# Attention, routed experts and a two-layer network: three scatters per group, a new order of the last products and of ScalarE's first block

**Profile.** How to read it: one execution, slowest core, us unless ns; L and a number is a source line. 1 busy time by engine, 2 the same in 40 slices (tenths; PEclk the granted TensorE clock), 3 DMA queues, 4 the chain that set the end, 5 groups by cost and what they waited for, 6 DMA issues and landing times.

```text
span 646.3 us, 12930 instructions
## 1 busy us (share of the span) xinstructions
PE 623.3 (96%) x4947; PEld 560.6 (87%) x4952; DVE 416.7 (64%) x1152; ACT 308.0 (48%) x716; POOL 196.4 (30%) x214
## 2 busy tenths in 40 slices
PE   7899999989999999999999999999999999999995
PEld 4788898759989888899999888999988989999994
DVE  8688887887566979854659798439577520035551
ACT  5877774411132664532236554322466542346652
POOL 5988870010101343121113331201233420123322
PEclk9899999797999999999999999999999999999998
DMA  7477754525260134027102510370017610000001
GB/s 256 148 261 262 262 196 164 181 92 196 93 243 1 66 120 150 2 76 258 51 2 85 196 56 2 123 259 2 2 66 249 245 45 17 1 1 1 2 0 49
DMA packets 31284, 72.36 MB, mean 112 GB/s; under 512 B 2940, under 2 KB 3000, under 8 KB 31224
## 3 DMA queue, kind: packets, MB, share of 16 engines
q1 hardware_dynamic: 27232, 60.69, 26.8%
q0 software_dynamic: 2048, 6.29, 3.2%
q10 hardware_dynamic: 1944, 4.56, 2.0%
HBM read 65.22 MB, written 6.32 MB: 111 GB/s over the span
## 4 chain that ended last, share of the span: by engine, by line
PE 77%; DVE 2%; ACT 1%; issue 1%; POOL 0%; POOLq 0%; ACTq 0%; DVEq 0%
PE bank L1604 21%; PE bank L1593 20%; PE bank L1502 14%; PE bank L1511 13%; PE bank L1389 3%; PE bank L1480 1%; PE bank L1458 1%; PE bank L1415 1%; DVE beats L941 0%; PE bank L1230 0%; PE bank L1442 0%; POOL out L626 0%; ACT g_neg L795 0%; ACT wi_hi L741 0%; DVE g L1212 0%
## 5 line engine op out<-in xcount | busy, mean ns | idle before, releaser
L603 POOL TENSOR_TENSOR wi_lo<-w_in,wi_hi 128x512 fp32r<-128x512 f32 x64 | 85.8, 1343 | 278.9 <-ACT wi_hi L741 278.9
L941 DVE TENSOR_SCALAR beats<-rank_row,key 128x512 bf16<-128x512 f32 (+11 forms) x144 | 91.6, 655 | 15.3 <-PE bank L1391 15.2
L1604 PE MATMUL bank<-wo_hi,g_lo 128*128 128x512 f32 x192 | 76.0, 396 | 0.0
L1604 PE MATMUL bank<-wo_lo,g_hi 128*128 128x512 f32 x192 | 75.7, 394 | 0.0
L1604 PE MATMUL bank<-wo_hi,g_hi 128*128 128x512 f32 x192 | 75.5, 393 | 0.0
L1212 DVE SCALAR_TENSOR_TENSOR g<-bank,g_neg 128x384 f32<-128x384 f32 x64 | 35.5, 555 | 57.4 <-ACT g_neg L795 57.2
L793 ACT ACTIVATE g_neg<-bank 128x384 f32<-128x384 f32 x64 | 31.4, 491 | 79.6 <-PE bank L1593 79.6
L1593 PE MATMUL bank<-y_hi,wi_hi 128*128 128x384 f32 x256 | 58.3, 349 | 1.3 <-DVE g L1212 1.3
L665 ACT ACTIVATE prob<-neg_s,neg_max 128x260 f32<-128x260 f32 x96 | 49.1, 512 | 18.9 <-DVE neg_max L852 17.6
L767 ACT ACTIVATE h_t<-bank 128x192 f32<-128x192 f32 x64 | 21.3, 332 | 76.4 <-PE bank L1502 76.4
L1593 PE MATMUL bank<-y_hi,wi_lo 128*128 128x384 f32 x256 | 55.3, 337 | 0.0
(11 more groups left out here) (178 smaller groups left out, 1363.3 us busy)
## 6 DMA issues: line engine op xcount, KB each, us to landing
w_a<-moe_w SPq DMA_DIRECT2D x8, 1024.0 KB, 5.1
w_a<-moe_w SPq DMA_DIRECT2D x4, 2048.0 KB, 10.3
w_b<-moe_w SPq DMA_DIRECT2D x8, 1024.0 KB, 5.2
w_b<-moe_w SPq DMA_DIRECT2D x4, 2048.0 KB, 10.2
k_raw<-k_t SPq DMA_DIRECT2D x11, 512.0 KB, 4.9
q_raw<-q_t SPq DMA_DIRECT2D x11, 512.0 KB, 4.0
w_in<-moe_w_in SPq DMA_DIRECT2D x8, 512.0 KB, 5.3
w_out<-moe_w_out SPq DMA_DIRECT2D x8, 512.0 KB, 5.2
```

The source lines that it names most:

```text
L603: nc.gpsimd.tensor_tensor(out=wi_lo[:, f % 2, :, :], in0=w_in[:, :, f * P:(f + 1) * P], in1=wi_hi[:, f % 2, :, :].bitcast(F32), op=ALU.sub ...
L941: return nc.vector.tensor_scalar(out=beats[:, c % 3, lo:hi], in0=rank_row[:, lo:hi], scalar1=key[:, c:c + 1], scalar2=None, op0=op)
L1604: last = nc.tensor.matmul(DOWN_BANK[t][:, :], a[:, f % 3, t * P:(t + 1) * P], w[:, f % 2, :], start=(f == 0 and n == 0), stop=(f == FC - 1 ...
```

**Starting point.**

| what | value |
|---|---|
| time, median of 3 | 646.5 us (645.95 to 647.51) |
| the profiled execution's own time | 648.22 us |
| its span | 646.3 us |
| granted TensorE clock, mean | 0.983 |
| TensorE busy (products) | 623.3 us, 96% |
| VectorE / ScalarE / GpSimd busy | 416.7 / 308.0 / 196.4 us |
| chain that ended last, TensorE's share | 77% |

**Computes.**

```python
x = attention(q, k, v)                     # window of 128 keys and 4 sinks; 2 x 768 tokens, 8 heads of 64
x = tokens as rows                         # 1536 x 512
assigned = greedy_by_sorted_logits(x @ w_gate)   # 8 experts, exactly 192 tokens each
for e in range(8):
    mask = assigned == e
    x[mask] = np.maximum(x[mask] @ w1[e], 0) @ w2[e]     # 512 -> 1024 -> 512
h = x @ w_in                               # 512 -> 2048
g = np.maximum(h, 0) + alpha * np.minimum(h, 0)
return g @ w_out                           # 2048 -> 512
```

**Change tried.** The token numbers for the output are laid out as three columns of 128, one per tile, and each tile is scattered by one indirect DMA. In the last group GpSimd does a small memset once block 13's `down` is done. Block 0's ReLU is put ahead of the rounding of block 2's weights on ScalarE. In `up` (from block 2) and `down` the products that need a weight's remainder come last, and the waits are placed at the first product that needs each part. The last group's blocks 14 and 15 are multiplied in an order by tile.

```diff
-        NS_OUT = 2 * TURNS
+        NS_OUT = GT
@@ GpSimd, end of group(j)
+                if j == NG - 1:
+                    pool.wait_ge(down_done, FC * j + FC - 2)
+                    nc.gpsimd.memset(awake[:, :], 0.0)
-                for n, (t, rows) in enumerate(ROWS[0] + ROWS[1]):
+                for t in range(GT):
                     pool.wait_ge(o_copied, GT * j + t + 1)
                     nc.gpsimd.indirect_dma_start(
                         out=out[:, :],
-                        out_offset=bass.IndirectOffsetOnAxis(ap=tok_now[0:rows.stop - rows.start, n:n + 1], axis=0),
-                        in_=o_sb[rows, t, :], in_offset=None,
+                        out_offset=bass.IndirectOffsetOnAxis(ap=tok_now[:, t:t + 1], axis=0),
+                        in_=o_sb[:, t, :], in_offset=None,
                     ).then_inc(scattered, 16)
@@ ScalarE, ffn(j)
-                    if f == 0:
-                        wi_top(j, 2)
                     nc.scalar.activation(g_neg[:, :], UP_BANK[f % 2][:, 0:GS], ACT.Relu, scale=-1.0).then_inc(neg_turned, 1)
                     act.wait_ge(neg_turned, FC * j + f + 2)
                     nc.scalar.mul(g_neg[:, :], g_neg[:, :], neg_alpha[:, f:f + 1]).then_inc(neg_ready, 1)
-                    if 0 < f < FC - 2:
+                    if f < FC - 2:
                         wi_top(j, f + 2)
@@ VectorE, move_tokens(j)
-                nc.vector.tensor_copy(tok_now[:, 0:4:3], tok_next[:, 0:4:3])
-                nc.vector.tensor_copy(tok_now[0:CAP - P, 1:3], tok_next[0:CAP - P, 1:3]).then_inc(tok_moved, 1)
+                nc.vector.tensor_copy(tok_now[:, 0:GT:GT - 1], tok_next[:, 0:4:3])
+                nc.vector.tensor_copy(tok_now[0:CAP - P, 1:2], tok_next[0:CAP - P, 1:2])
+                nc.vector.tensor_copy(tok_now[CAP - P:P, 1:2], tok_next[0:CAP - P, 2:3]).then_inc(tok_moved, 1)
@@ TensorE, up(f)
-                    pe.wait_ge(wi_split, FC * j + f + 1)
+                    if f < 2:
+                        pe.wait_ge(wi_split, FC * j + f + 1)
+                    else:
+                        pe.wait_ge(wi_hi_done, FC * j + f + 1)
-                    passes = [(w, y, c) for w, y in ((wi_hi, y_hi), (wi_lo, y_hi), (wi_hi, y_lo)) for c in range(DC)]
+                    parts = ((wi_hi, y_hi), (wi_lo, y_hi), (wi_hi, y_lo)) if f < 2 else ((wi_hi, y_hi), (wi_hi, y_lo), (wi_lo, y_hi))
+                    passes = [(w, y, c) for w, y in parts for c in range(DC)]
                     for n, (w, y, c) in enumerate(passes):
+                        if f >= 2 and n == 2 * DC:
+                            pe.wait_ge(wi_split, FC * j + f + 1)
@@ TensorE, down
-                def down(f):
-                    pe.wait_ge(g_split, FC * j + f + 1)
-                    pe.wait_ge(wo_split, FC * j + f + 1)
+                def down(f, tiles=range(GT)):
+                    pe.wait_ge(g_hi_done, FC * j + f + 1)
+                    pe.wait_ge(wo_hi_done, FC * j + f + 1)
-                    for t in range(GT):
-                        for n, (a, w) in enumerate(((g_hi, wo_hi), (g_hi, wo_lo), (g_lo, wo_hi))):
+                    for t in tiles:
+                        for n, (a, w) in enumerate(((g_hi, wo_hi), (g_lo, wo_hi), (g_hi, wo_lo))):
+                            if t == 0 and n == 1:
+                                pe.wait_ge(g_split, FC * j + f + 1)
+                            if t == 0 and n == 2:
+                                pe.wait_ge(wo_split, FC * j + f + 1)
@@ TensorE, the loop of ffn(j)
+                    if j == NG - 1 and f == FC:
+                        for block, tile in ((0, 0), (0, 1), (1, 0), (0, 2), (1, 1), (1, 2)):
+                            down(FC - 2 + block, (tile,))
+                        return
```

More of the change, by code:

```diff
@@ L172, in program @@
         awake = sb("awake", [1, 1])
-        tok_now = sb("tok_now", [P, 4], U32)
+        tok_now = sb("tok_now", [P, GT], U32)
         in_slot, beats = in_turn([("in_slot", [P, NT, CAP], F16)], [("beats", [P, 3, N], BF16)])
@@ L1607, in down @@
                             last.then_inc(tile_done, 1)
-                    last.then_inc(down_done, 1)
+                        if t == GT - 1:
+                            last.then_inc(down_done, 1)
                 for f in range(FC + 2):
+                    if j == NG - 1 and f == FC:
+                        for block, tile in ((0, 0), (0, 1), (1, 0), (0, 2), (1, 1), (1, 2)):
+                            down(FC - 2 + block, (tile,))
+                        return
                     if f < FC:
```

**Predicted.** The prediction took TensorE to bound the kernel in the steady blocks, with gains only at the four group starts (2.1 us) and the end (2.2 us): 4.3 us off, 642.2 us, range 640.8 to 644.6.

**After the run.** New time over old: 0.9945, so faster.

| | before | after |
|---|---|---|
| median | 646.69 us (11 runs, 645.95 to 649.04) | 643.29 us (11 runs, 641.16 to 644.93) |
| ratio, 95% interval | | 0.9945 [0.9933, 0.9957], 3.6 us less [2.8, 4.3] |
| span of the profiled execution | 646.3 us | 639.6 us |
| TensorE busy | 623.3 us, 96% | 620.0 us, 97% |

A forecast was written before the change was run, and what follows sets the result against it.

The forecast's parts named there:

- the bulk of the new order: Steady blocks: TensorE bounds them and the number of products stays, so remainders multiplied last and earlier waits bring nothing there.
- The rival: Three waits among each of 64 blocks' products open 0.045 us bubbles, 8.7 us, time 651 us; chance of slower 0.04.
- The group starts: Start of each group's final layer: ReLU ahead of the weights' rounding saves about 0.52 us, 2.1 us over four groups.
- just in time: Group starts: the remainder takes GpSimd 1.29 us and is wanted only after eight products, 1.4 us.
- The end: After the last products: tile 0 complete 0.69 us sooner, three scatters, the last 1.9 to 2.5 us earlier; 2.2 us taken.
- the upper value: End, memset keeps GpSimd ready: scatters start at about 637.0, 638.3 (tile 1's copy) and 639.6; last 2.5 us earlier.
- the sum: Whole kernel: 2.1 us from the group starts and 2.2 us from the end, 4.3 us off, 642.2 us.
- the two cases: End: scatters at about 637.0, 638.3, 639.6 if the memset keeps GpSimd ready; otherwise at 637.6, 638.9, 640.1.
- Block 15's remainder: Last group's end: this remainder of the weights becomes ready only shortly before its use, so some tenths may be lost.

**Why the prediction was right, and which term was off.**

The forecast was 642.2 us, 4.3 us under before, in a range of 640.8 to 644.6 us. Measured were 643.29 us, ratio 0.9945 [0.9933, 0.9957], and when the same kernel ran again on another occasion 642.40 us, ratio 0.9917 [0.99, 0.9934].

**The main cause.** Two pieces of time left the chain that ended last. Between the first group's `up` and the last products (from block 13 of the last group on), where TensorE is now busy all the time, the trace went from 426.45 to 424.06 us. This is the wait at the start of four final layers, 0.60 us each. From there to the end it went from 14.18 to 11.83 us: three scatters instead of four, GpSimd kept ready by the memset, and the first tile complete sooner. Each of the two was shown alone in the traces. With only the end changed the two stretches were 426.42 and 11.82 us, and the kernel took 645.11 us, ratio 0.9965 [0.995, 0.998]. With only the starts changed they were 424.11 and 14.26 us; by time this kernel took 645.67 us, ratio 0.9984 [0.9968, 0.9999], only 1.0 us less, and what took the rest is the open end below.

**That the bulk of the new order brings nothing: right.** The prediction held that TensorE bounds the steady blocks and that remainders multiplied last save no time there. In the trace after, TensorE is busy 424.06 of 424.06 us in the middle stretch, and the whole saving there, 2.39 us, is four times 0.60. The rival, three new waits per block opening bubbles worth 8.7 us, did not come: with the two new waits in `down`, and `up` as before, the middle took 426.42 us against 426.45 before. The third, in `up`, came with the starts, and the 2.39 us less leave no room for it to cost.

**The group starts: mechanism right, term too small.** Forecast were 0.52 us each, one ScalarE operation at its pitch, 2.1 us in all. Measured were 0.60 us each, 2.4 us. The term left out that the ReLU starts 0.06 us sooner after block 0's products than the rounding did in its place. Nearly all of the 0.64 us gap went: weight loads of block 2 went on without an idle time that the trace shows. That the remainder would be ready just in time also held, 572.24 us for a use at 572.32 us. With the order of the products in `up` and the wait for the remainder in front of them as before, but the ReLU still first, the weight loads stood 1.39 us instead of 0.64, and the kernel took 648.83 us. So the place of the ReLU and the order of the products only pay together.

**The end: right in size, with one wait put at nothing.** Forecast was a last scatter 1.9 to 2.5 us earlier, the upper value if the memset keeps GpSimd ready; the sum took the mean, 2.2. The memset did keep it ready, and still the last scatter came 2.20 us earlier (7.70 us after the start of the last products for 9.90). The forecast started the second scatter right when tile 1's copy ended; it began 0.27 us later, and everything behind it with it. That the mean of the two cases fits is luck. The span gained 2.35 us, because its part after the last scatter's start also fell, from 4.28 to 4.13 us.

Putting the fourth scatter back costs 1.35 us (13.18 for 11.83 us), taking the memset away 0.39 us (12.22 us). Block 15's remainder, feared to come late, cost at most 0.03 us: it was ready at 631.33 us, its weight load started at 631.39, and tile 1 was complete after 5.53 us instead of 5.50. What is left of the gain, 0.6 us, is by subtraction the earlier completion of tile 0, whose copy starts 0.67 us sooner than before (4.17 us after the start of the last products for 4.84); the order of the tiles was not tried alone. More was not to be had from tile 0: the second scatter now waits for the copy of tile 1, which is complete no sooner than before.

The first scatter came 0.27 us after its copy with the memset, 633.22 - 632.45 = 0.77 us without, and 0.78 us in the kernel before (0.72 us in the prediction, which took the mean of three copies, 0.65 us, for the first, which is 0.59 us long). The Trainium skill, in Perfetto Trace Analysis, section DMA Instruction — SWDGE (GPSIMD), says that the profiled end of such a transfer is where its descriptors are made, not where the data have moved. The trace agrees: the last scatter's row is 0.97 us long, while these scatters land 2.7 us after their issue (median of 12), and the span ends 4.13 us after the last one's start.

**What the sum left out.** The prediction went from 646.5 us as if the rest of the kernel stood still. It doesn't. In eight traces the part ahead of the first group's final layer took 203.57 to 207.13 us, while the middle of the five traces with the changed starts in full stayed within 424.06 to 424.11 us. The code of that part is the same in all eight but for the one copy of token numbers on VectorE, and the copy is not the reason: from the first of these copies to the first `up` it is 32.03 to 32.37 us, with the extra one or without.

The granted clock falls to half, 1.2 GHz, for about 3 to 7 us at a time. Each of the eight traces has falls at two of three places, 121 to 129 us, 130 to 136 us and 146 to 155 us, and four have one more between 16 and 28 us; after 155 us the clock stood at 2.4 GHz in all eight until the last product was done. Where a fall lands matters. The trace without the memset had one from 132 to 136 us and that of the repeated kernel after one from 146.5 to 150.5 us, both with one of the same length near 123 us and none before; from the first weight load of `beats` (146.00 and 145.60 us) on, the second took 1.6 us longer to the first `up`, and its whole first stretch was 1.18 us longer. The falls are not all of it: with falls at the same places, the kernel with only the end changed had 204.66 us and the one with only the starts changed 205.23 us.

The Trainium skill, in TensorE: Matmul & The Clock Gate, section Part 1: The HAM clock gate, says that a gate sets this clock by how busy the engine has been. The trace of the kernel before agrees in that thin stretches stand ahead of its falls: weight loads were busy 1.88 of the 4 us before the fall at 16 us, 2.53 of the 4 us before the one at 122 us and 0.65 of the 2 us before the one at 146 us, while the middle stretch, without a fall, has 390.12 of 426.45 us. Not every thin stretch is followed by a fall: with only the starts changed the weight loads were busy 1.82 of the 4 us up to 16 us, and the clock stayed at full speed.

Differences of this size in the first stretch can explain why the comparison gave 3.6 us and the repetition 5.4 us, on either side of the 4.74 us that the traces show. **What stays open** is why they fall so unevenly on the kernels. With only the starts changed, 8 of 12 runs had a mean clock of 0.984 to 0.987, against 5 of the 23 runs of the kernel before beside it at 0.980 to 0.985, and the first stretch was 205.6 us by the median span against 204.3 us. On the chip of the repetition it was the kernel before that had low clocks, 0.980 to 0.987 in four of nine runs, and none of nine runs of the changed kernel, with the memset or without, was under 0.990. Three traces of low-clocked runs (the kernel before at 0.983, and two at 0.985, one of them with the changed starts) had all their falls ahead of the changed stretches and after the last product. So no trace shows the changed part to lose clock. But chance was not shown to be enough either: the kernel without the memset took 641.33 to 641.68 us in all four runs, 0.85 us less than with it by the medians, though its trace shows the end 0.39 us longer. Whether a kernel as it is built has a first stretch of its own length was not tested.

**What to carry to other kernels.**

Look at the first blocks of each stage: an operation that prepares data for a later block, placed ahead of one that the next product waits for, costs its full length once per stage, even where the steady state hides it. Moving it is worth something only if what it prepares is then needed later, here by multiplying the remainder last. When a change is worth half a per cent, compare stretch by stretch between landmarks of the same code, for the total moves by as much through parts that nobody touched.

**What the runs showed of the hardware.**

- A scatter of 64 rows holds GpSimd nearly as long as one of 128: 0.90 us for 0.97, at a pitch of 1.20 us for 1.28. Two scatters joined into one saved 1.35 us at the end.
- GpSimd's first scatter after an idle time of 10.8 us began 0.77 us after the copy that released it; with a memset that ended 2.7 us earlier it began after 0.27 us. A 0.09 us operation that nothing needs was worth 0.39 us.
- More waits on TensorE whose semaphores are already there opened no gap: two more in each of 64 `down` and one more in 56 of the 64 `up`, and the middle stretch was at 100% busy.
- The same code took 203.57 to 207.13 us in eight traces, with the granted clock at half in places that differ from one execution to the next.
